# Where two groups of PE transposes and one masked copy stand in the loop of a fused attention and expert kernel

### What is the reference?

```python
# attention: B, H, S, D = 4, 8, 768, 64; window 128, 4 sinks
scores = scale * q @ k.T                       # kept: sinks, or 0 <= row - col < window
a = softmax(where(keep, scores, -1e9)); attn = a @ v
x = attn as (3072, 512)
# dense block, 512 -> 1024 -> 512
h = x @ w_in
solu = h * softmax(h)
ln = (solu - mean(solu)) / sqrt(var(solu) + 1e-6) * g_ln
x = ln @ w_out
# experts
e = argmax(x @ w_gate); gate = softmax(x @ w_gate)[e]
out = gate * (maximum(x @ w1[e], 0) @ w2[e])
```

### What does the change do?

For iterations after the first: the first four solu transposes move from behind all value products to between the second and the third pair of heads; the transposes of heads 4 to 7 (flip(a, 1)) move from behind the 36th of m2's 48 matmuls to behind the 48th; and DVE's masked copy of heads 0 to 3 moves from ahead of the solu statistics to behind them. No instruction is added or removed.

```diff
                 if with_invert:
                     invert(t + 1, 3)
-                    if with_keep and not lone(t + 1):
+                    if t == 1 and not lone(t + 1):
                         keep_prev(t + 1, 0)
...
                 dve.tensor_tensor(lnst[:, 19:20], lnst[:, 15:16], lnst[:, 17:18], ALU.add).then_inc(ln_step, 1)
+                if with_invert and t > 1 and not lone(t + 1):
+                    keep_prev(t + 1, 0)
...
+                split_values = t > 1 and att and moe
                 if x2:
-                    m2(t - 1, 0, 36)
+                    m2(t - 1, 0, 48 if split_values else 36)
                 if att:
                     flip(a, 1)
-                if x2:
+                if x2 and not split_values:
                     m2(t - 1, 36, 48)
                 if att:
                     flip_sinks(a)
                     for p in range(HP):
+                        if split_values and p == HP // 2:
+                            flip_solu(t, 0)
                         pv(a, p, par)
-                if moe:
+                if moe and not split_values:
                     flip_solu(t, 0)
```

### What did one profiled run look like?

The page is one execution under the profiler, slowest core; times in us unless marked ns, Lnnn a source line. Parts: engine busy times, 40 slices in busy tenths (PEclk is TensorE's granted clock), DMA queues, the critical chain, the costliest instruction groups (busy, mean ns, idle before and its releaser), DMA issues.

```text
span 838.5 us, 16749 instructions
## 1 busy us (share of the span) xinstructions
PE 807.7 (96%) x5091; PEld 682.9 (81%) x5092; DVE 487.7 (58%) x1592; ACT 440.4 (53%) x1034; POOL 431.4 (51%) x585
## 2 busy tenths in 40 slices
PE   7879999999999999999999999999999999999995
PEld 5669888888888888888888878888788888888884
DVE  6697787888778888778886662324424232322120
ACT  6765666665556666556655534445636342532221
POOL 7866885777758777588863613040714030310000
PEclk7999999999999999999999999999999999999999
DMA  9522223222232322223114786263837161011110
GB/s 337 213 81 65 90 99 110 96 77 78 77 101 90 120 84 77 86 77 97 57 39 147 254 263 192 65 205 136 277 102 228 52 232 40 25 50 38 44 38 22
DMA packets 38256, 95.64 MB, mean 114 GB/s; under 512 B 4909, under 2 KB 6957, under 8 KB 38192
## 3 DMA queue, kind: packets, MB, share of 16 engines
q1 hardware_dynamic: 30000, 74.88, 27.0%
q0 software_dynamic: 4160, 12.61, 3.9%
q10 hardware_dynamic: 4032, 7.37, 3.0%
HBM read 80.14 MB, written 15.76 MB: 114 GB/s over the span
## 4 chain that ended last, share of the span: by engine, by line
PE 85%; DVE 5%; ACT 3%; POOL 3%; issue 2%; DMA 1%; ACTq 0%; POOLq 0%; SPq 0%; DVEq 0%
PE HB L1788 17%; PE XB L1636 16%; PE HB L1607 15%; PE bank L1811 13%; PE bank L1817 6%; PE bank L1545 3%; PE bank L1797 3%; PE bank L1567 2%; PE bank L1569 2%; PE bank L1530 2%; PE bank L1531 2%; PE HB L1653 2%; DVE LTl L1144 2%; PE bank L1770 1%; ACT LTh L793 1%
## 5 line engine op out<-in xcount | busy, mean ns | idle before, releaser
L648 POOL DMA_INDIRECT out<-yr,ids x28 | 28.4, 1013 | 212.0 <-ACT yr L967 203.7
L731 ACT ACTIVATE prob<-prob,nmax 128x260 f32<-128x260 f32 (+1 forms) x192 | 93.3, 489 | 58.0 <-DVE nmax L1063 57.9
L1409 DVE TENSOR_TENSOR hTl<-bank,hTh 128x512 fp32r<-128x512 f32 x54 | 36.7, 690 | 138.9 <-ACT hTh L961 136.1
L638 POOL TENSOR_TENSOR WL<-est,WH 128x1024 fp32r<-128x1024 f32 x24 | 58.5, 2467 | 56.3 <-ACT WH L843 56.2
L533 POOL TENSOR_SCALAR prob<-prob,rinv 128x132 f32<-128x132 f32 (+1 forms) x188 | 69.0, 379 | 34.9 <-DVE rinv L1082 24.7
L529 POOL TENSOR_TENSOR prob<-prob 128x256 f32<-128x256 f32 x80 | 59.7, 746 | 52.3 <-ACT prob L731 51.8
L955 ACT ACTIVATE hbuf<-HB 128x512 f32<-128x512 f32 x54 | 32.2, 597 | 83.1 <-PE HB L1788 83.1
L1237 DVE TENSOR_TENSOR WL<-est,WH 128x1024 fp32r<-128x1024 f32 x40 | 49.7, 1276 | 44.6 <-ACT WH L843 44.4
L1063 DVE CUSTOM_DVE_ANT_0 prob<-bank,mask 128x260 f32<-128x260 f32 (+1 forms) x192 | 70.0, 401 | 3.5 <-PE bank L1531 2.6
L843 ACT CAST WH<-est 128x1024 fp32r<-128x1024 f32 x64 | 63.2, 1045 | 15.0 <-issue 12.9
L967 ACT ACTIVATE yr<-bank,gates 128x512 f32 (+1 forms) x28 | 19.3, 688 | 95.5 <-PE bank L1817 95.4
(11 more groups left out here) (207 smaller groups left out, 2044.0 us busy)
## 6 DMA issues: line engine op xcount, KB each, us to landing
est<-w SPq DMA_DIRECT2D x64, 512.0 KB, 4.8
kraw<-kT SPq DMA_DIRECT2D x24, 528.0 KB, 3.7
qraw<-qT SPq DMA_DIRECT2D x24, 512.0 KB, 4.6
xs<-routed ACTq DMA_DIRECT2D x28, 257.0 KB, 2.8
vt<-v SPq DMA_DIRECT2D x24, 256.0 KB, 2.6
routed<-padrow SPq DMA_DIRECT2D x8, 257.0 KB, 4.1
wst<-w_in SPq DMA_DIRECT2D x4, 512.0 KB, 7.0
parked<-w_outT SPq DMA_DIRECT2D x4, 512.0 KB, 9.1
```

The lines of the kernel that those rows point to most:

```text
L731: act.activation(prob[:, h, scored(a)], prob[:, h, scored(a)], ACT.Exp, bias=nmax[:, h:h + 1], scale=-1.0, accum_out=esum[:, h, 0:1]).then ...
```

### How fast was the old version?

| what | before |
| --- | --- |
| median of three runs | 840.92 us |
| profiled execution, its own time | 840.17 us |
| its span | 838.5 us |
| PE busy | 807.7 us, 96% of the span |
| DVE / ACT / POOL busy | 58% / 53% / 51% |
| chain that ended last, PE share | 85%; DVE 5%, ACT 3%, POOL 3%, issue 2% |
| PE idle before m1, released by LTl of L1144, from 60 to 480 us | 3.2 us in 16 waits, longest 0.6 us |
| one iteration, m1's start to the next m1's start | 305.89 to 324.33 us, 18.44 us |
| in it: m2's start, sink transpose, first pv | 313.85, 320.03, 320.23 us |
| DVE keep_prev of the first heads (L1090) | 316.79 us, 0.67 us long |
| POOL waits for the solu statistics (L1140) | 0.34 us before 319.17 us |
| POOL's two passes over ubuf (L568) | 320.21 us, 1.51 us together |
| DVE's low part of q (L1195) | 321.76 us, 1.22 us long |

### What did the forecast say?

PE was taken to bound the loop, with only idle time between iterations to win: 0.16 us in each of 21 changed iterations, 3.4 us in all, giving 837.6 us with a range of 835.2 to 840.8.

### Did it help?

Change in run time: +1.6%.

The changed kernel took 853.95 us (median of six runs, 851.74 to 855.28) against 840.82 us (six runs, 840.28 to 841.21): a ratio of 1.0155, with a 95% interval of 1.0143 to 1.0166. It is slower by 13.1 us. The profiled execution took 853.24 us, its span is 851.5 us, 13.0 more than before.

The account below looks back on a forecast made before the run.

Parts of the forecast that it names:

- The later transposes of heads 4 to 7 cost nothing if their copies are in time: On PE before the third pair of heads: transposes started at about 319.6 are ready at 321.54, the pair comes at 321.65.
- margin of 0.1 us: Between the copies of heads 4 to 7 being ready, 321.54, and the third pair of heads, about 321.65.
- The strongest way to be slower: Third pair of heads waits 0.3 us in 18 iterations, passed to the sinks: 5.4 us lost, about 843 us; slower 0.12.
- That wait goes: PE's 0.16 us idle before m1, released by LTl, vanishes because LTl comes about 0.7 us earlier.
- 0.16 us per iteration as won: Net PE gain per loop iteration, over the 21 iterations changed: 3.4 us.
- one more change between products and transposes: On PE, the added switch from splitting the value products takes back some 0.05 to 0.1 us.
- The gain of 0.26 us in the sum: On DVE after the sink products, xTl can start near 323.82 instead of 324.10, put at 0.26 us earlier.
- The masked copy of heads 0 to 3 ends near 319.1: On DVE, the moved copy ends before the value products at 320.23 and lets POOL begin 0.3 us earlier.
- So that ubuf is in time for the earlier transposes: POOL, begun 0.3 us earlier, delivers ubuf in time for the solu transposes moved ahead of the last two pairs.

### Why was the prediction wrong?

The prediction was 837.6 us, with a range of 835.2 to 840.8 and a chance of 0.12 for slower; measured were 853.95 us.

- **What made the kernel slower.** Three VectorE instructions that began about 0.4 to 0.6 us behind GpSimd's scatter of a routed row block were held until GpSimd's next instruction, the low part of K, was over. The late transposes delay the second masked copy (that of heads 4 to 7), and the step of the expert order (pick) and the low part of q stand behind that copy on VectorE. In the first iteration with pick the copy begins 0.83 us ahead of the first value products before (373.88 and 374.71 us), and 0.61 us behind their start after (376.42 and 375.81):

```profile
373.88 0.69 DVE L1090 TENSOR_TENSOR pts<-bank,below 128x512 f32<-128x512 f32 x1
376.42 0.69 DVE L1090 TENSOR_TENSOR pts<-bank,below 128x512 f32<-128x512 f32 x1 [1.43 <-ACT pts L746]
```

  In three iterations pick or the low part of q then slips into that stretch: VectorE instructions of 4.10, 3.20 and 3.23 us, TensorE still for 7.2 us, and some 4.75 us more because its clock falls to 0.50 at each stop. With pick put ahead of that copy the kernel took 841.25 us; with GpSimd made to wait for q in those iterations, and all else in the changed order, it took 841.68 us. That isolates 12.3 to 12.7 of the 13.1 us.
- **The step that failed** is "The later transposes of heads 4 to 7 cost nothing if their copies are in time". It asked for one reader of the copies, the third pair of heads, and found a margin of 0.1 us. In that it was right: in the iteration that it read, the copy was done at 322.78 us and the third pair came at 323.13. It didn't ask what stands behind the copy on VectorE. In that iteration there is slack, 1.66 us of waiting for ubuf, and the low part of q lost none of its time. Four of the 21 iterations have a step more there, and these weren't looked at. The strongest way to be slower was sought in the same place, the third pair of heads, and is not what cost the 13.1 us. It does come when the solu transposes go back behind all value products and pick stays early: TensorE waits 4.1 us in 18 places for the copy, and the kernel takes 846.02 us.
- **"That wait goes"**, said of the next hidden product's wait for the low part of the solu rows (LTl), was right: 3.2 us in 16 waits fell to 0.2 us in one.
- **"0.16 us per iteration as won" was mis-sized.** The 17 changed iterations without pick took 0.08 us more together. The low part of the attention output (xTl) does start sooner after the sink products, 1.32 us instead of 1.51, and from the sink products to the next hidden product it is 1.44 us instead of 1.74. But from the first value products to the sink products TensorE takes 324.21 - 321.47 = 2.74 us instead of 322.59 - 320.23 = 2.36: 0.38 us more, where 0.05 to 0.1 was allowed for one more change between products and transposes. The trace before already had more: from the last value products to the transposes is 322.18 - 321.81 = 0.37 us, between value products 0.22. The gain of 0.26 us in the sum is also 0.02 too small by its own numbers (324.10 - 323.82 = 0.28). The profile's forms name the difference, 128x64 stationary tiles for the value products and 128x128 for the transposes. "TensorEngine Tiling (Array Packing)" of the Trainium skill, Key Properties, says that a change of tiling mode drains TensorE; the trace is in line with it, with 0.38 us for going into and out of the value products a second time, but no run here changed the shapes, so this reason is not shown. That it isn't a wait for the masked copy is shown by the iteration at 359 us, which has no masked copy and has the same step from transposes to products, 0.59 us (358.81 to 359.40), and by the run with the transposes of heads 4 to 7 back in the out product, where the copy was done long before and the step was 0.59 us too.
- **"The masked copy of heads 0 to 3 ends near 319.1"**: it ended at 320.32, against value products at 321.47, which is the forecast on a timeline 1.2 us later in that iteration. But it also frees the bank for the transposes of heads 4 to 7, which the prediction did not say: with those back at the 36th matmul and the copy left late, TensorE waits 15.4 us in 18 places and the kernel takes 862.75 us.
- **"So that ubuf is in time for the earlier transposes"** held where there is a masked copy. In the three iterations without one, TensorE waits for ubuf, 1.5 us together; the wait ahead of the scores that these had before is 1.3 us shorter in its place.

What stays open is the 1.13 us by which the changed kernel's profile is later before the changed iterations have done anything, 0.77 us of it ahead of tile 0's hidden product. No run here was made for it; in the four other runs, whose code up to there is the changed kernel's, that place lies at 69.28 to 70.71 us, so executions differ there by more than the 1.13.

### What carries over to other kernels?

Before something is moved later on an engine, follow what stands behind it on that engine, and do so in the iterations that carry extra work too; one typical iteration does not show them. Where VectorE and GpSimd work side by side, an order that leaves VectorE's small instructions in its idle time, ahead of the wait, cost nothing here and kept them away from GpSimd's long ones. A stop of TensorE of over 2 us was paid here with another 1.4 to 1.7 us at half clock.

### What did the runs show of the hardware?

- The hold is not in proportion to the work: an addition of 1x8 numbers that began 0.42 us behind a scatter lasted 3.20 us instead of 0.15, and a copy of 1x24 begun 0.38 us behind one 3.23 instead of 0.17. Each time a low part of K of over 2.4 us followed the scatter with a gap of 0.03 us.
- The scatter alone held nothing. Where no low part of K follows, a low part of q begun 0.60 us behind the scatter took 1.22 us, in the changed kernel and in the one where GpSimd waits for q; begun 0.42 us behind it, in the one with the transposes of heads 4 to 7 back, also 1.22. "SBUF — State Buffer" of the Trainium skill, Who interferes with whom, says that a VectorE instruction with two SBUF inputs contends with a GpSimd instruction that reads SBUF, and its section "SBUF: two separate sides" that whichever starts first has the shared pair for the whole instruction while the other fully blocks. The trace agrees as to which instructions meet: the addition ends 0.03 us after low K, and xTl, which reads the attention output from PSUM, begun 0.61 us behind a scatter with low K next, kept its 0.69 us (417.58 us, in the kernel where GpSimd waits for q); the copy of 1x24, with one input, was held too. It differs as to who came first: by its recorded start the addition is 0.73 us ahead of low K (399.71 and 400.44) and is held all the same. GpSimd's spans are rough, and why the hold begins that early stays open.
- Between two plain instructions of GpSimd VectorE did not wait for the second. In the kernel before, the same addition begins 0.25 us into two passes over ubuf (the second starts at 393.96), takes 0.54 us and ends at 393.98:

```profile
393.44 0.54 DVE L1328 TENSOR_TENSOR star_f<-star_f 1x8 f32<-1x8 f32 x1
```

```profile
393.19 1.53 POOL L568 TENSOR_SCALAR ubuf<-ubuf,pw 128x512 f32<-128x512 f32 x2
```

- With low K next, the start matters by tenths of a microsecond. Started 0.06, 0.07, 0.14 or 0.21 us after the scatter, the low part of q took 1.22 us; started 0.41, 0.44 and 0.58 us after it, 4.29, 4.25 and 4.10 us. And started 0.13 us ahead of the scatter (321.76 and 321.89 us, in the kernel before) it kept its 1.22 us, and the scatter took 2.08 us where it takes 1.12. "Who interferes with whom" in "SBUF — State Buffer" of the Trainium skill has it, as inferred, that such a VectorE instruction takes only the read interface while descriptor generation needs the write interface; this longer scatter does not agree. GpSimd's spans are rough, so these tenths are those of the record. What the scatter does at which moment was not tried.
- Three waits of TensorE of 2.2 to 2.6 us each came with a fall of the granted clock to 0.50, 1.2 GHz, for some 3 us; around the three waits of 0.65 us in the kernel before it stayed at 1.00.
